# Channel attention and two MLPs on one core: eight plain products for the last step, folding from the first transposed block, and another order of the filling steps

## What was changed

Three parts. (1) The last step's second-MLP output is computed by eight plain block products instead of seven with block sums; their weights include block 0 of the last step's output weights, which is split into `w0` during the first MLP; the results are added in place and stored in three parts. (2) In the softmax, VectorE's sums of the first tile's form and ScalarE's split of it leave their place in the chain, one part of the last chunks' matmuls moves ahead of the q norms, two warm-up matmuls go, VectorE copies the first transposed block right after its transposes, and two folds read it before the second block is transposed and copied. (3) The order of the filling steps 0 to 7 is another on TensorE, VectorE and ScalarE.

```diff
@@ last step: products, placed beside the seven of the step before
+        SPARE = (7, 1)
+        PLAIN = [(OUT_AT[2], (1, 1), (3, 7)), (OUT_AT[4], (0, 1), (2, 7)), (OUT_AT[3], (1, 0), (3, 2)),
+                 (SPARE, (0, 0), (2, 2))]
+                def plain_output(o):
+                    (at, half), *products = PLAIN[o]
+                    if o == 0:
+                        pe.wait_ge(lo_first_ready, 1)
+                        pe.wait_ge(w0_ready, 1)
+                        pe.wait_ge(last_step, 1)
+                    if o == 1:
+                        pe.wait_ge(last_step, 5)
+                    if o == 2:
+                        pe.wait_ge(lo_second_ready, 1)
+                    for w, place in products:
+                        for j in range(2):
+                            w_hi, w_lo = (o2w[STEPS - 1][:, part, w - 1, j, :] if w else w0[:, part, j, :]
+                                          for part in range(2))
+                            mm = three_passes(banks[:, at, half, :], w_hi, w_lo, g_hi[:, place, j, :],
+                                              g_lo[:, place, j, :], False, w > 1 and j == 1)
+                    mm.then_inc(plain_done, 1)
@@ TensorE, end
-                for q in range(M1 + 3, LAST):
+                for q in range(M1 + 3, ALL):
                     second_mlp(q)
+                output2(ALL - 2, (3,))
+                hidden(3, ALL - 1)
+                output2(ALL - 2, (1, 2, 7, 5, 6, 4))
+                for o in range(4):
+                    plain_output(o)
@@ ScalarE, end
+                silu_ps(ALL - 1)
+                hi_24(ALL - 2)
+                hi_first_blocks()
+                silu(ALL - 1)
+                copy_p1()
+                hi_second_blocks()
@@ VectorE, end
+                lo_13(ALL - 2)
+                c12(ALL - 1)
+                lo_24(ALL - 2)
+                lo_first_blocks()
+                last_sums()
+                lo_second_blocks()
+                last_sum_3()
+                last_sum_1()
+                last_sum_2()
+                last_sum_0()
@@ VectorE
+                def last_sums():
+                    p1, p17 = o_part[:, 1, :], o_part[:, 0, :]
...
+                    nc.vector.tensor_tensor(p17, p1, at(7, HALF), ALU.add).then_inc(last_step, 1)
...
+                    nc.vector.tensor_tensor(xo[:, 2, :], p1, at(6, HALF), ALU.add).then_inc(last_step, 1)
...
+                    nc.vector.tensor_tensor(xo[:, 1, :], p17, at(6, HALF), ALU.add).then_inc(last_step, 1)
...
+                    nc.vector.tensor_tensor(xo[:, 2, :], xo[:, 2, :], at(5, HALF), ALU.add).then_inc(last_step, 1)
...
+                    nc.vector.tensor_tensor(xo[:, 0, :], xo[:, 1, :], at(5, HALF), ALU.add).then_inc(last_step, 1)
+                def last_sum_0():
+                    dve.wait_ge(plain_done, 4)
+                    dve.wait_ge(last_step, 5)
+                    nc.vector.tensor_tensor(xo[:, 0, :], xo[:, 0, :], banks[:, SPARE[0], SPARE[1], :],
+                                            ALU.add).then_inc(last_xo[0], 1)
@@ stores of the last tile
+                sp.wait_ge(last_xo[3], 1)
+                sp.wait_ge(last_xo[1], 1)
+                sp.dma_start(y_end[:, 1:4:2, :], xo[:, 1:4:2, 0:n]).then_inc(y_last[0], 16)
+                sp.wait_ge(last_xo[2], 1)
+                sp.dma_start(y_end[:, 2, :], xo[:, 2, 0:n]).then_inc(y_last[1], 16)
+                sp.wait_ge(last_xo[0], 1)
+                sp.dma_start(y_end[:, 0, :], xo[:, 0, 0:n]).then_inc(y_last[2], 16)
@@ softmax: TensorE
                 for c in range(N_CHUNKS - 3, N_CHUNKS):
                     last_chunk(c, 0)
+                last_chunk(N_CHUNKS - 3, 1)
                 pe.wait_ge(acc_ready, N_CHUNKS + 2)
...
-                for c in range(N_CHUNKS - 3, N_CHUNKS):
+                for c in range(N_CHUNKS - 2, N_CHUNKS):
                     last_chunk(c, 1)
-                keep_warm(3)
+                keep_warm(1)
...
+                transpose(0)
                 fold(0, 0)
+                transpose(1)
+                fold(1, 0)
                 fold(0, 1)
-                fold(1, 0)
                 fold(1, 1)
+                fold(2, 0)
                 hidden(1, 0)
-                fold(2, 0)
+                fold(2, 1)
                 hidden(6, 0)
...
@@ softmax: VectorE
-                sums_of_form(0)
                 dve.wait_ge(ident_ready, 1)
...
-                lo_of_form(0)
...
+                dve.wait_ge(eT_ready, 1)
+                nc.vector.tensor_copy(eT[:, 0, :], eT_ps[0]).then_inc(eT_copied[0], 1)
...
+                two_of_form(0)
+                scale_of_rows()
+                third_of_form(0)
+                last_of_form(0)
+                split_piece(0)
+                lo_of_form(0)
                 slot5(0)
@@ softmax: ScalarE
-                hi_of_form(0)
                 copy_cross(1)
                 root_of_k(1)
                 exponential(0)
                 exponential(1)
-                copy_eT(0)
-                copy_eT(1)
...
                 split_piece(0)
+                split_piece(1)
+                hi_of_form(0)
+                copy_eT()
                 move_low(0)
...
```

More of the change, by code:

```diff
@@ L233, in channel_attention_two_mlps @@
         eT_ready = sem("eT_ready")
-        eT_copied = sem("eT_copied")
+        eT_copied = [sem(f"eT_copied_{k}") for k in range(KC)]
         w_hi_ready = sem("w_hi_ready")
         w_lo_ready = sem("w_lo_ready")
-        fold_ready = sem("fold_ready")
+        fold_ready = [sem(f"fold_ready_{k}") for k in range(KC)]
         wu_low_ready = sem("wu_low_ready")
@@ L286, in channel_attention_two_mlps @@
         o_copied = sem("o_copied")
+        w0_hi_ready = sem("w0_hi_ready")
+        w0_ready = sem("w0_ready")
+        hi_first_ready = sem("hi_first_ready")
+        lo_first_ready = sem("lo_first_ready")
+        hi_second_ready = sem("hi_second_ready")
+        lo_second_ready = sem("lo_second_ready")
+        p1_copied = sem("p1_copied")
+        plain_done = sem("plain_done")
+        last_step = sem("last_step")
+        last_xo = [sem(f"last_xo_{a}") for a in range(4)]
+        y_last = [sem(f"y_last_{a}") for a in range(3)]
         relay_done = sem("relay_done")
@@ L368, in _ @@
                 load_form(1)
-                for q in range(ALL + 4):
+                for q in range(ALL):
                     t, s = q // STEPS, q % STEPS
@@ L405, in _ @@
                         load_w(1, 3)
-                sp.wait_ge(y_stored, 16 * TILES)
+                y_end, n = y_of[TILES - 1], N[TILES - 1]
+                sp.wait_ge(last_xo[3], 1)
[5 more added lines that the diff above has]
+                sp.dma_start(y_end[:, 0, :], xo[:, 0, 0:n]).then_inc(y_last[2], 16)
+                sp.wait_ge(y_stored, 16 * (TILES - 1))
+                for done in y_last:
+                    sp.wait_ge(done, 16)
             @block.gpsimd
@@ L598, in hi_24, with hi_first_blocks, hi_second_blocks, copy_p1 @@
                     nc.scalar.activation(g_hi[:, 5:7, :, 0:n], work[:, 6:8, :, 0:n], ACT.Copy).then_inc(hi_24_ready, 1)
+                def hi_first_blocks():
+                    act.wait_ge(sil_ps_ready, M1)
+                    act.wait_ge(o_done[1], M1 - 1)
+                    act.wait_ge(lo_24_ready, M1 - 2)
+                    nc.scalar.activation(g_hi[:, 1:8:6, :, 0:HALF], work[:, 1:3, :, 0:HALF],
+                                         ACT.Copy).then_inc(hi_first_ready, 1)
+                def hi_second_blocks():
+                    act.wait_ge(sil_ready, M1)
+                    act.wait_ge(o_done[2], M1 - 1)
+                    act.wait_ge(o_done[3], M1 - 1)
+                    nc.scalar.activation(g_hi[:, 0:3:2, :, 0:HALF], work[:, 0:4:3, :, 0:HALF],
+                                         ACT.Copy).then_inc(hi_second_ready, 1)
+                def copy_p1():
+                    act.wait_ge(y_step, 8 * (TILES - 1))
+                    act.wait_ge(o_done[3], M1 - 1)
+                    act.wait_ge(o_done[1], M1 - 1)
+                    nc.scalar.activation(o_part[:, 1, :], banks[:, OUT_AT[1][0], OUT_AT[1][1], :],
+                                         ACT.Copy).then_inc(p1_copied, 1)
                 def copy_out(t):
@@ L672, in first_mlp @@
                         hi_of_raw(t - 2)
+                    if s == 2 and t == 2 + 2 * STEPS:
+                        hi_of_w0()
                     if t >= 1 and s >= 2:
@@ L713, in _ @@
[L713 to L731, removed]
@@ L732, in _ @@
-                turns(1)
+                hi_high(2)
+                s2(0)
+                hi_sums(1)
+                s3(0)
+                s1(1)
+                hi_sums(2)
+                turns_ps(0)
+                s2(1)
+                turns(0)
+                hi_first(2)
+                hi_first(3)
+                move_low(3)
+                s3(1)
+                sine(0)
+                turns_ps(1)
+                turns(1)
+                hi_high(3)
```

(203 more changed lines are left out.)

86 lines of the change are left out of this document (56 added, 30 removed).

## The computation

```
qn, kn = q, k divided by their norms over the 6016 tokens
a      = softmax(kn^T qn / tau)              # 256 x 256, over channels
x      = v @ a                               # 6016 x 256
h      = x @ w_in;   x = (h * cos(h)) @ w_out       # 256 -> 2048 -> 256
h      = x @ w_in2;  y = (h / (1 + exp(-h))) @ w_out2
```

## Where the time went without the edit

| | |
|---|---|
| time, median of 3 | 1029.88 us (1029.69 to 1032.36) |
| profiled execution, its own time | 1029.3 us |
| its span in the trace | 1027.2 us |
| TensorE matmul busy | 1016.4 us (99%) |
| VectorE busy | 949.4 us (92%) |
| ScalarE busy | 803.6 us (78%) |
| granted TensorE clock, mean | 0.999 |
| share of TensorE in the chain that ended last | 92% |

### Its profile

The page is one execution under the profiler, slowest core; times in us unless marked ns, Lnnn a source line. Parts: engine busy times, 40 slices in busy tenths (PEclk is TensorE's granted clock), DMA queues, the critical chain, the costliest instruction groups (busy, mean ns, idle before and its releaser), DMA issues.

```text
span 1027.2 us, 21191 instructions
## 1 busy us (share of the span) xinstructions
PE 1016.4 (99%) x8714; PEld 1005.2 (98%) x8714; DVE 949.4 (92%) x1063; ACT 803.6 (78%) x874; POOL 1.5 (0%) x14
## 2 busy tenths in 40 slices
PE   9999999999999999999999999999999999999997
PEld 9969999999999999999999999999999999999997
DVE  7989899999999999998887689999999999999997
ACT  7778778778788788787777678788788788788775
POOL 0000000000000000000000000000000000000000
PEclk9999999999999999999999999999999999999999
DMA  8830011230331312304145501101101101101000
GB/s 276 288 117 22 1 57 41 95 134 21 114 121 35 114 65 77 127 22 164 37 165 236 184 2 37 42 2 41 42 2 42 42 1 42 42 2 41 22 22 21
DMA packets 18285, 76.03 MB, mean 74 GB/s; under 512 B 1808, under 2 KB 5904, under 8 KB 16144
## 3 DMA queue, kind: packets, MB, share of 16 engines
q1 hardware_dynamic: 18192, 74.72, 21.0%
HBM read 47.71 MB, written 27.00 MB: 73 GB/s over the span
## 4 chain that ended last, share of the span: by engine, by line
PE 92%; DVE 2%; DMA 2%; issue 1%; ACT 1%; DVEq 0%; SPq 0%; ACTq 0%
PE banks L1311 31%; PE banks L1315 30%; PE banks L1314 30%; DMA qk_raw<-qk 2%; DVE sq_sum L817 1%; DVE qk_lo L811 1%; PE banks L1361 1%; ACT qk_hi L426 0%; DMA form<-v_tiles 0%; ACT g_hi L579 0%; DVE xf_lo L855 0%; DVE g_lo L1005 0%; ACT work L556 0%; ACT g_hi L536 0%; PE banks L1322 0%
## 5 line engine op out<-in xcount | busy, mean ns | idle before, releaser
L1314 PE MATMUL banks<-g_lo,w1out 128*128 128x256 f32 (+1 forms) x768 | 212.2, 276 | 0.0
L1311 PE MATMUL banks<-g_hi,w1out 128*128 128x256 f32 (+1 forms) x768 | 212.1, 276 | 0.0
L1315 PE MATMUL banks<-g_hi,w1out 128*128 128x256 f32 (+1 forms) x768 | 211.9, 276 | 0.0
L1311 PE MATMUL banks<-xf_hi,h1w 128*128 128x256 f32 (+1 forms) x672 | 187.2, 279 | 1.1 <-ACT s_part L497 0.6
L1311 PE MATMUL banks<-g_hi,o2w 128*128 128x256 f32 (+1 forms) x672 | 185.5, 276 | 1.3 <-DVE g_lo L999 1.2
L1314 PE MATMUL banks<-xf_lo,h1w 128*128 128x256 f32 (+1 forms) x672 | 185.6, 276 | 0.0
L1314 PE MATMUL banks<-xf_lo,h2w 128*128 128x256 f32 (+1 forms) x672 | 185.5, 276 | 0.0
L1314 PE MATMUL banks<-g_lo,o2w 128*128 128x256 f32 (+1 forms) x672 | 185.5, 276 | 0.0
L1315 PE MATMUL banks<-xf_hi,h1w 128*128 128x256 f32 (+1 forms) x672 | 185.5, 276 | 0.0
L1315 PE MATMUL banks<-xf_hi,h2w 128*128 128x256 f32 (+1 forms) x672 | 185.5, 276 | 0.0
L1311 PE MATMUL banks<-xf_hi,h2w 128*128 128x256 f32 (+1 forms) x672 | 185.5, 276 | 0.0
(11 more groups left out here) (126 smaller groups left out, 2304.3 us busy)
## 6 DMA issues: line engine op xcount, KB each, us to landing
w_scr<-w_split SPq DMA_DIRECT2D x8, 1792.0 KB, 7.5
qk_raw<-qk SPq DMA_DIRECT2D x23, 512.0 KB, 4.5
h2w<-w_scr SPq DMA_DIRECT2D x4, 1792.0 KB, 8.1
o2w<-w_scr SPq DMA_DIRECT2D x4, 1792.0 KB, 8.2
form<-v_tiles SPq DMA_DIRECT2D x11, 512.0 KB, 3.7
x_scr<-xo SPq DMA_DIRECT2D x11, 512.0 KB, 2.6
form<-x_scr SPq DMA_DIRECT2D x11, 512.0 KB, 4.1
y_tiles<-xo SPq DMA_DIRECT2D x11, 512.0 KB, 5.0
```

The costliest lines, as they stand in the source:

```text
L1311: nc.tensor.matmul(out, w_hi, m_hi, start=start, stop=False, skip_group_check=True)
L1314: nc.tensor.matmul(out, w_hi, m_lo, start=False, stop=False, skip_group_check=True)
L1315: return nc.tensor.matmul(out, w_lo, m_hi, start=False, stop=stop, skip_group_check=True)
```

## A guess before measuring

TensorE, 99% busy, was taken to bound the kernel, with time to win only at its two ends. Gains of 0.7 (softmax), 0.8 (filling) and 3.1 us (tail) sum to 4.6 us, so 1025.3 us, range 1023.6 to 1027.8.

## On the chip

The edit hardly moved the run time (-0.43%).

The changed kernel takes 1025.96 us (median of 6 runs, 1024.68 to 1026.58), beside 1029.79 us for the kernel before in the same comparison. That is 3.8 us less; the ratio is 0.9957, 95% interval 0.9944 to 0.9970. The forecast was 1025.3 us, range 1023.6 to 1027.8.

A forecast was written before the change was run, and what follows sets the result against it.

The forecast's parts named there:

- the end: After the steady state: fewer TensorE waits, fewer final additions and a smaller last store give 3.1 us.
- the front: Softmax and pipeline filling together: forecast to gain 1.5 us, from 0.7 us and 0.8 us.
- stops that go: TensorE's last products: low parts ready in time, so a wait and a second gap vanish, 1.4 us.
- six more matmuls: Eight plain products at the kernel's close: extra TensorE work at about 0.113 us each, costing 0.7 us.
- the 1.17 us wait: TensorE at the last step's products: claimed to go, as the first blocks' low parts should be ready.
- the second stop: TensorE between its last products: a gap of some 0.1 to 0.3 us, claimed to go.
- The additions behind the last matmul: After TensorE's last matmul: of 2.1 us one addition of 0.42 us stays, a gain of 1.6 us.
- The store's part: Last store: 128 KB instead of 512 KB, estimated 0.8 us less.
- The first fold: Softmax: VectorE copies block 0 at once, so folding begins near 56.2 instead of 56.89, gaining 0.7 us.
- The filling: Pipeline filling: one more fold before the first hidden product hides some of TensorE's 1.3 us waits, gaining 0.8 us.
- The rival of the forecast: Pipeline filling: a late low part makes TensorE wait 5 us more, giving 1030.3 us; no separate chance given.

## Review

### Why the prediction was right in sum, and where its steps missed

The time was forecast at 1025.3 us and came out at 1025.96, 3.8 us under the kernel before where 4.6 us had been forecast. The direction and the place of the gain were right: it is made at the end of the kernel. With the new end put alone into the kernel before, the time is 1025.96 us as well (ratio 0.9958, interval 0.9944 to 0.9972), and with the new front alone it is 1029.71 beside 1029.93 us (ratio 0.9999). That is the main cause of the outcome. That the sum came within 0.7 us is in part luck: the end gave 0.6 us more than forecast, and the front, for which 1.5 us had been forecast, gave 0.6 us in one pair of traces and nothing that the times can show.

**The end, forecast 3.1 us, measured 3.7 us.** Three terms, each read in the traces; the first two were not run apart from each other. TensorE's last matmul comes 1.20 us earlier relative to the steady state, where the forecast had 0.7 us (1.4 us of stops that go, less 0.7 us for six more matmuls). The mechanism is the forecast's, the size of the first part was too small. The plain products need only the gated values themselves, whose first low parts are ready at 1013.79, 0.8 us before the first plain product starts. So the 1.17 us wait goes, and the second stop, and also the slow restart after each: 1.9 us together, less 0.7 us for the six matmuls. The additions behind the last matmul fell by 1.67 us; 1.6 us was forecast. The store's part fell by 0.8 us in the traces, as forecast: with the last tile stored in one piece of 512 KB, the changed kernel took 1026.86 us, 0.9 us more, and its span ended 3.2 instead of 2.2 us after the last addition. The Trainium skill, in "DMA: Bandwidth & Descriptors", section "Anatomy of one DMA — SWDGE (gpsimd) path", gives a transfer a fixed time and a part that goes with its bytes at 436 GB/s. It fits this to transfers issued from GpSimd, and the stores here are issued from SyncE. By that page the 384 KB fewer in the last store would be an estimated 0.9 us; the trace agrees, with 2.6 us to landing for 512 KB and 1.7 us for 128 KB.

**The first fold, forecast 0.7 us earlier, measured 1.46 us.** A fold multiplies a transposed block of the softmax into the first MLP's weights, and the first one ends the softmax chain. The forecast counted only the first block's copy and said that the exponentials would hardly move, as their table load sets the first one. The copy's part is 0.46 us: from the first transposes to the fold it is 1.04 us instead of 1.50. The other 1.00 us is the step that was put at nearly nothing: the exponentials moved, since the table load itself comes after the norms and starts at 52.34 instead of 53.13 us, and the first transposes at 54.39 instead of 55.39. A good part of this comes from taking the first tile's form sums (1.27 us) and their high part (1.3 us) out of VectorE's and ScalarE's way. With both back at their old places in the changed kernel, the first fold started at 57.01 instead of 55.43 us; that trace was already 0.8 us later before the softmax, and the rest, 0.8 us, is what this work costs the chain. The time rose by 0.84 us, to 1026.80 us.

**The filling, forecast 0.8 us better, measured 0.85 us worse.** The filling is the first steps of the first MLP, up to about 90 us, before the pipeline is full. This is the step that failed: "one more fold ahead of the first hidden product should hide some". The forecast put TensorE's waits there at 1.3 us and wanted 0.8 us of them back. They come to 1.11 us between 65 and 90 us in the kernel before and to 1.07 us in the changed one: waits for ScalarE's copies of partial products now end at 76.37, 81.69 and 83.46 us, and nothing was won. I took these waits for slack that a reordering would fill. I then took them for the work moved into this stage, and that fell too: with 2.6 us of it taken out of VectorE and ScalarE, the three waits were 0.21, 0.56 and 0.18 us, the same to a hundredth. What in the order sets each of them was not tried further. On top of that the lead shrank: of the 1.46 us at the first fold 0.61 us is left in the steady state. The second block's transposes now stand between the folds and take 0.22 us (57.22 to 57.44). The other 0.63 us is no idle time in the profile but lies in TensorE's restarts and small stops, which lose 2.69 us up to 98 us instead of 2.06 against the undisturbed pitch. Which instructions cause them stays open.

**The rival of the forecast,** a late low part that makes TensorE wait while the pipeline fills, was priced at 1030.3 us. It is real, and the new filling order is what avoids it. With the new softmax chain, the old filling order and the old end, the kernel took 1032.87 us, 2.9 us more than the kernel before. The first tile's form sits in the only form buffer; its split now comes after the softmax, so the next tile's load is issued at 60.37 instead of 57.24 us, and VectorE, which the old order puts in front of that form, stood 3.21 us. TensorE waited 3.91 us for the weights behind it and then ran at a granted clock of 0.50. This is the trace of the slowest of seven executions (1035.64 us); the mean clock of the five fastest was 0.998 instead of 0.996, so the stretch at half clock was probably shorter in them. With VectorE's three sums of that form placed later in the same kernel the time was 1030.17 us. In the changed kernel the load is as late, at 60.47 us, and the first of the three sums stands at 67.55 us without a wait. So the new order bought no time against the kernel before, but it paid for the new chain: without it the front would have cost 2.9 us, and 2.7 us of this are the place of three additions.

The Trainium skill has a rule that bears on that load in "DMA: Bandwidth & Descriptors", section "Rules for kernel authors": issue the DMA early and wait on its semaphore late. The runs agree, from the waiting side: the later wait was worth 2.7 us.

### What to carry to other kernels

At the end of this kernel the shorter dependency counted, not the fewest matmuls: products that need no block sums of the gated values, at six matmuls more, additions placed before the last product and a small last store won 3.7 us together. When work is moved out of a chain, look at what buffer it frees and which load waits for that buffer, and put the first reader of that load late. An earlier start of one stage is worth at the end only what the next one leaves of it: here 0.6 of 1.46 us in one pair of traces, and too little to show in the times.

### What the runs showed of the hardware

- TensorE, idle for 3.91 us up to 66.90 us in the kernel with the new softmax chain and the old filling order, came back at a granted clock of 0.50, that is 1.2 instead of 2.4 GHz, until about 73 us. Four matmuls of 512 columns then took 3.67 us, beside 1.90 us at full clock. The waits of up to 1.2 us in the other kernels left the clock at 1.00. The Trainium skill describes the two levels in "TensorE: Matmul & The Clock Gate", section "What's actually happening", and says that activity releases the throttle; the trace agrees.
- Executions of one kernel differ by more than the front's 0.6 us: the changed kernel's six lie between 1024.68 and 1026.58 us. The traces show a part of it between 130 and 160 us, where the same stretches of 10 us hold 91, 91 and 90 matmuls in the changed kernel's and 88, 88 and 87 in that with the form sums put back, with no wait shown. That costs the second trace about 1.2 us, which its form sums did not cause: three of the other six traces lose some 0.5 us in the same place. What slows TensorE there stays open.

```profile
130.00:140.00 10.00, 10.00 (x91) 10.00 (x90) 9.61 (x9) 7.47 (x9) 0.10 (x1) 1.00 0.40 118
140.00:150.00 10.00, 10.00 (x91) 10.00 (x90) 9.32 (x11) 7.03 (x8) 0.00 (x0) 1.00 0.07 28
150.00:160.00 10.00, 10.00 (x90) 10.00 (x90) 9.44 (x11) 8.54 (x9) 0.10 (x1) 1.00 0.01 2
```

```profile
130.00:140.00 10.00, 10.00 (x88) 10.00 (x87) 9.24 (x8) 7.76 (x8) 0.00 (x0) 1.00 0.27 84
140.00:150.00 10.00, 10.00 (x88) 10.00 (x86) 9.15 (x10) 7.27 (x7) 0.10 (x1) 1.00 0.22 62
150.00:160.00 10.00, 10.00 (x87) 10.00 (x86) 9.45 (x11) 7.81 (x8) 0.00 (x0) 1.00 0.01 2
```
